# Attention's weighted sum with tokens in the partitions, and the softmax division moved behind it

**Profile.** How to read it: one execution, slowest core, us unless ns; L and a number is a source line. 1 busy time by engine, 2 the same in 40 slices (tenths; PEclk the granted TensorE clock), 3 DMA queues, 4 the chain that set the end, 5 groups by cost and what they waited for, 6 DMA issues and landing times.

```text
span 786.6 us, 14256 instructions
## 1 busy us (share of the span) xinstructions
PE 770.1 (98%) x5142; PEld 681.0 (87%) x5142; DVE 564.4 (72%) x1153; ACT 444.1 (56%) x878; POOL 396.1 (50%) x351
## 2 busy tenths in 40 slices
PE   7899999999999999999999999999999999999998
PEld 5678788888888888888998999999988998989997
DVE  7999999999999999994548735554447443473423
ACT  7998877778787777787555413442234322342210
POOL 6788965676767676766333203642145502563100
PEclk9999999999999999999999999999999999999999
DMA  8944587454646765546782012200212001300101
GB/s 313 366 129 137 210 293 245 164 184 162 240 170 216 245 211 201 205 150 239 241 271 92 1 46 89 81 1 1 80 55 81 1 28 55 107 28 1 55 1 67
DMA packets 57429, 107.37 MB, mean 136 GB/s; under 512 B 6032, under 2 KB 30736, under 8 KB 57360
## 3 DMA queue, kind: packets, MB, share of 16 engines
q1 hardware_dynamic: 57216, 106.40, 39.9%
q10 hardware_dynamic: 144, 0.07, 0.0%
HBM read 91.31 MB, written 15.14 MB: 135 GB/s over the span
## 4 chain that ended last, share of the span: by engine, by line
PE 86%; ACT 4%; POOL 4%; issue 3%; DVE 2%; DMA 2%; SPq 0%; ACTq 0%; POOLq 0%; DVEq 0%
PE ps L946 23%; PE ps L879 21%; PE ps L768 17%; PE ps L753 9%; PE ps L713 5%; PE ps L681 4%; PE ps L620 3%; PE ps L722 1%; POOL p_sb L1684 1%; ACT p_sb L1026 1%; PE ps L788 1%; DMA wo<-wo_d 1%; POOL p_sb L1690 1%; DMA w_raw<-moe_w_a_in 1%; PE ps L760 1%
## 5 line engine op out<-in xcount | busy, mean ns | idle before, releaser
L1432 DVE MAX8 m<-work 128x8 f32<-128x576 f32 x216 | 160.0, 808 | 0.0
L879 PE MATMUL ps<-x_hi,w_hi 128*128 128x256 f32 (+1 forms) x448 | 132.7, 296 | 0.2
L1782 POOL TENSOR_TENSOR u_sb<-u_sb,p_sb 128x256 f32<-128x256 f32 (+1 forms) x32 | 31.6, 988 | 161.0 <-DVE u_sb L1567 161.0
L946 PE MATMUL ps<-w_hi,h_lo 128*128 128x512 f32 x286 | 111.8, 391 | 0.0
L1438 DVE MATCH_REPLACE8 work<-m,work 128x576 f32<-128x576 f32 x144 | 111.7, 805 | 0.0
L946 PE MATMUL ps<-w_lo,h_hi 128*128 128x512 f32 x286 | 111.7, 390 | 0.0
L946 PE MATMUL ps<-w_hi,h_hi 128*128 128x512 f32 x286 | 111.5, 390 | 0.0
L1574 DVE TENSOR_TENSOR c_sb<-ps,p_sb 128x256 f32<-128x256 f32 (+1 forms) x32 | 14.7, 458 | 118.3 <-PE ps L879 118.3
L1684 POOL TENSOR_TENSOR p_sb<-s_sb,p_sb 128x576 f32<-128x576 f32 x54 | 76.2, 1433 | 30.9 <-ACT p_sb L1026 30.9
L879 PEld LDWEIGHTS ps<-x_hi,w_hi 128*128 128x128 f32 x448 | 84.4, 188 | 2.0 <-DVE u_sb L1554 0.3
L1187 ACT ACTIVATE h_hi<-c_sb 128x256 fp32r<-128x256 f32 (+1 forms) x32 | 14.3, 446 | 119.1 <-DVE c_sb L1574 119.1
(11 more groups left out here) (169 smaller groups left out, 2075.8 us busy)
## 6 DMA issues: line engine op xcount, KB each, us to landing
wo<-wo_d SPq DMA_DIRECT2D x96, 512.0 KB, 5.1
w_raw<-moe_w_in SPq DMA_DIRECT2D x32, 256.0 KB, 3.2
w_raw<-moe_w_in SPq DMA_DIRECT2D x16, 512.0 KB, 4.8
wo_d<-wo SPq DMA_DIRECT2D x12, 512.0 KB, 4.1
s_d<-s_ahead SPq DMA_DIRECT2D x7, 576.0 KB, 7.6
s_late<-s_d SPq DMA_DIRECT2D x7, 576.0 KB, 7.1
w_raw<-moe_w_a_in SPq DMA_DIRECT2D x4, 768.0 KB, 7.7
w_raw<-moe_w_b_in SPq DMA_DIRECT2D x4, 768.0 KB, 9.5
```

What stands on the lines that cost most here:

```text
L879: mm = nc.tensor.matmul(ps[:, bank, 0:NH[g]], w, x, start=first and c == n == 0, stop=last and c == HK - 1 and n == 2, skip_group_check=True)
L946: mm = nc.tensor.matmul(ps[:, DOWN_BANKS[j], 0:DM], h[:, f, tok], w[:, f, :], start=m == f == n == 0, stop=m == (FM - 2 if e == E - 1 and ...
L1432: nc.vector.max(m8[:, par, i, 8 * r:8 * r + 8], work[:, i, :]).then_inc(ve_top, 1)
```

**Old kernel.**

| what | value |
|---|---|
| time, median of 3 runs | 789.54 us (789.0 to 790.93) |
| time of the profiled execution | 788.49 us |
| its span | 786.6 us, 14256 instructions |
| TensorE matmul busy | 770.1 us (98%) |
| TensorE weight load busy | 681.0 us (87%), beside the matmuls |
| VectorE busy | 564.4 us (72%) |
| ScalarE busy | 444.1 us (56%) |
| GpSimd busy | 396.1 us (50%) |
| chain that ended last, by engine | TensorE 86%, ScalarE 4%, GpSimd 4%, VectorE 2% |
| granted TensorE clock | full in every slice |

**Computes.**

```python
scores = scale * np.matmul(q, k.transpose(0, 1, 3, 2))
kth = np.partition(scores, -top_k, axis=-1)[..., -top_k:-top_k + 1]
scores = np.where(scores >= kth, scores, -1000000000.0)
scores = scores - np.max(scores, axis=-1, keepdims=True)
attn = np.exp(scores)
attn = attn / (np.sum(attn, axis=-1, keepdims=True) + 1e-09)
attn_out = np.matmul(attn, v)
...
x = attn_out.transpose(0, 2, 1, 3).reshape(B * S, H * D)
x = (x @ w_a) * (x @ w_b) @ w_out
...
p = domain_probs / (domain_probs.sum(-1, keepdims=True) + 1e-09)
for e in range(E):
    out += p[:, e:e + 1] * (np.maximum(x @ w1[e], 0.0) @ w2[e])
```

**Change tried.** The transposed p becomes the stationary operand and v the moving one, so that the weighted sum has the tokens in the partitions. The products of the two heads go one after the other into two stretches of 64 columns of the bank, and the chunk that holds the last 64 keys of both heads is one product of 128 columns. ScalarE reads the sum from PSUM and multiplies each head by its reciprocals (`x_out`), and TensorE transposes it back into the same bank (`x_transpose`): in the first tile after each pair, later four at a time after each tile. The diagonals, the turned and spread reciprocals and the scaling of p on ScalarE and GpSimd go, the reciprocals are made for each pair in every tile, and `weighted_sum` of a pair waits for `x_out` of the pair before.

```diff
             def weighted_sum(n):
...
+                if n:
+                    pe.wait_ge(ac_xo, 2 * n)
                 pe.wait_ge(ac_pT, 2 * n + 2)
...
                 for tok, b in toks:
-                    for c in range(KC):
+                    for c in range(KC - 1):
                         for head in range(2):
-                            mm = nc.tensor.matmul(ps_x[head * D:(head + 1) * D, pr * P + tok.start:pr * P + tok.stop],
-                                                  v_sb[b][:, c, 2 * pr + head, :], pT[:, head if c < KC - 1 else 1, c, tok],
-                                                  start=c == 0, stop=c == KC - 1)
+                            first = pr * P + head * D
+                            nc.tensor.matmul(ps_x[tok, first:first + D], pT[:, head, c, tok], v_sb[b][:, c, 2 * pr + head, :],
+                                             start=c == head == 0, stop=False, skip_group_check=True)
+                    mm = nc.tensor.matmul(ps_x[tok, pr * P:(pr + 1) * P], pT[:, 1, KC - 1, tok], v_sb[b][:, KC - 1, 2 * pr:2 * pr + 2, :],
+                                          start=False, stop=True, skip_group_check=True)
                 mm.then_inc(pe_x, 1)
+
+            def x_transpose(first, last):
+                pe.wait_ge(ac_xo, 2 * last + 2)
+                for n in range(first, last + 1):
+                    cols = slice(n % PR * P, (n % PR + 1) * P)
+                    tr = nc.tensor.transpose(ps_x[:, cols], x_s[:, cols], ident[:])
+                tr.then_inc(pe_xt, 1)
...
             for n in range(LAG_AB, LAST + 1):
...
                 if n + 1 < NP and n + 1 not in HELD:
                     scores(n + 1)
...
+                if turned_tile(n) is not None:
+                    x_transpose(PR * turned_tile(n), PR * turned_tile(n) + PR - 1)
                 if sent_of(n) is not None:
                     send(sent_of(n))
...
-                if spread_tile(n + 1) is not None:
-                    pe.wait_ge(ac_pT, 2 * pair_of(n) + 2)
-                    inv_spread(spread_tile(n + 1))
                 if pair_of(n) is not None:
                     weighted_sum(pair_of(n))
...
             def p_transpose(n):
                 for head in range(2):
-                    if n < PR:
-                        pe.wait_ge(ac_d, 2 * n + head + 1)
-                    if n >= OLD * PR:
-                        pe.wait_ge((ac_m, po_m)[head], n - OLD * PR + 1)
                     pe.wait_ge(ac_e, 2 * n + head + 1)
...
-            def normalise(n):
-                h = 2 * (n % PR)
-                act.wait_ge(ve_den, summed(n))
-                copy(p_sb[:, 0, :], p_sb[:, 0, :], ACT.Copy, scale=x_inv0[:, h:h + 1]).then_inc(ac_m, 1)
...
+            def x_out(n):
+                t, pr = divmod(n, PR)
+                act.wait_ge(pe_x, n + 1)
                 act.wait_ge(ve_den, n + 1)
...
+                if t:
+                    act.wait_ge(pe_xt, PR + t - 1)
+                for h in (2 * pr, 2 * pr + 1):
+                    cols = slice(h * D, (h + 1) * D)
+                    copy(x_s[:, cols], ps_x[:, cols], ACT.Copy, scale=x_inv0[:, h:h + 1]).then_inc(ac_xo, 1)
...
             def x_hi(t):
-                if t < OLD:
-                    act.wait_ge(ve_xu, t)
-                else:
-                    act.wait_ge(pe_x, PR * (t + 1))
+                act.wait_ge(pe_xt, PR + t)
...
-            def normalise(n):
-                h = 2 * (n % PR) + 1
-                pool.wait_ge(ve_den, summed(n))
-                nc.gpsimd.tensor_scalar(p_sb[:, 1, :], p_sb[:, 1, :], x_inv0[:, h:h + 1], None, ALU.mult).then_inc(po_m, 1)
```

More of the change, by code:

```diff
@@ L86, in build @@
         xu = sb("xu", [P, DM])
-        diag = at("diag", [P, 2, P], F32, top[0])
         x2_out_sb = sb("x2_out_sb", [P, DK, P])
         inv_at = top[0]
-        inv_b = sb("inv_b", [P, DM])
+        x_s = sb("x_s", [P, DM])
         m8 = sb("m8", [P, 2, 2, TOP_K])
@@ L96, in build @@
         x_inv0 = sb("x_inv0", [P, H])
-        x_inv = sb("x_inv", [P, PR, P // PR])
-        invT = sb("invT", [P, P])
-        pick = sb("pick", [P, P])
         zero = sb("zero", [P, P])
@@ L246, in build @@
         pe_g, ac_g = sem("pe_g"), sem("ac_g")
-        pe_i, ac_i, po_pick, po_z = (sem(n) for n in ("pe_i", "ac_i", "po_pick", "po_z"))
+        pe_xt, ac_xo, po_z = (sem(n) for n in ("pe_xt", "ac_xo", "po_z"))
         pe_a, pe_b, pe_h, pe_w, pe_z = (sem(n) for n in ("pe_a", "pe_b", "pe_h", "pe_w", "pe_z"))
@@ L253, in build @@
         ac_xT, ac_a, ac_b, ac_h = (sem(n) for n in ("ac_xT", "ac_a", "ac_b", "ac_h"))
-        po_xT, ac_x0, ac_d, ac_n = (sem(n) for n in ("po_xT", "ac_x0", "ac_d", "ac_n"))
+        po_xT, ac_x0, ac_n = (sem(n) for n in ("po_xT", "ac_x0", "ac_n"))
         ac_w, ac_wo, ac_y, ac_z = (sem(n) for n in ("ac_w", "ac_wo", "ac_y", "ac_z"))
@@ L259, in build @@
         ac_h11, ac_h12, ac_h21, ac_h22 = (sem(n) for n in ("ac_h11", "ac_h12", "ac_h21", "ac_h22"))
-        ve_z, ve_top, ve_den, ve_xu, ve_xT, ve_pr = (sem(n) for n in ("ve_z", "ve_top", "ve_den", "ve_xu", "ve_xT", "ve_pr"))
+        ve_z, ve_top, ve_den, ve_xT, ve_pr = (sem(n) for n in ("ve_z", "ve_top", "ve_den", "ve_xT", "ve_pr"))
         ve_s, ve_acc = sem("ve_s"), sem("ve_acc")
@@ L269, in build @@
         po_w, po_wo, po_h, po_hl, po_w2 = (sem(n) for n in ("po_w", "po_wo", "po_h", "po_hl", "po_w2"))
-        ac_m, po_m = sem("ac_m"), sem("po_m")
         TOPN = 14
@@ L352, in pair_of, with turned_tile @@
             return unit(n - 1)
-        def scaled_tile(n):
+        def turned_tile(n):
             return (n - PR - 1) // PR if n % PR == 1 and 1 <= (n - PR - 1) // PR < NT else None
[L357 to L367, removed]
+        EARLY = 3
         def late(n):
-            return OLD * PR < n <= NP
+            return EARLY * PR < n <= NP
         def finished_tile(n):
@@ L665, in scores_near, with p_transpose @@
                 mm.then_inc(pe_g, 1)
-            def p_transpose(n, t):
+            def p_transpose(n):
                 for head in range(2):
-                    if n < PR:
-                        pe.wait_ge(ac_d, 2 * n + head + 1)
-                    if n >= OLD * PR:
-                        pe.wait_ge((ac_m, po_m)[head], n - OLD * PR + 1)
                     pe.wait_ge(ac_e, 2 * n + head + 1)
@@ L676, in p_transpose @@
                     for c in range(KC - 1):
-                        out, keys = ps_pT[head][:, c * P:(c + 1) * P], p_row[:, first + c * P:first + (c + 1) * P]
-                        if n < PR:
-                            tr = nc.tensor.matmul(out, keys, diag[:, head, :], start=True, stop=True)
-                        else:
[L681 to L690, removed]
+                        tr = nc.tensor.transpose(ps_pT[head][:, c * P:(c + 1) * P], p_row[:, first + c * P:first + (c + 1) * P], ident[:])
+                    if head:
+                        tr = nc.tensor.transpose(ps_pT[1][:, (KC - 1) * P:KC * P], p_row[:, S - KL:S + KL], ident[:])
                     tr.then_inc(pe_pT, 1)
@@ L696, in weighted_sum @@
                     pe.wait_ge(ld_v[0], 48)
-                    pe.wait_ge(ve_z, 4)
+                    pe.wait_ge(ve_z, 3)
                     pe.wait_ge(ac_t, 8)
@@ L720, in h_transpose @@
                 pe.wait_ge(ac_b, copied(u))
+                if u == PR - 1:
+                    pe.wait_ge(ac_h, 2 * u)
                 for c in range(FC):
@@ L723, in h_transpose @@
                 tr.then_inc(pe_h, 1)
[L725 to L736, removed]
             def send(u):
@@ L813, in first_slot @@
                         zeros(ps_y[:, FS:FS + P], FILL[n], n <= 2)
-                    p_transpose(n - 1, None)
+                    p_transpose(n - 1)
                     if n < LAG_AB - 1:
@@ L819, in first_slot @@
                         scores(n + 2)
+                        x_transpose(n - 1, n - 1)
                 if n >= 2:
                     partial(n - 2)
+                if n == LAG_AB - 1:
+                    x_transpose(n - 1, n - 1)
             for n in range(LAG_AB):
@@ L826, in _ @@
                 m, u = units_of(n)[-1] if units_of(n) else None, turned_unit(n)
-                if spread_tile(n) is not None:
-                    pe.wait_ge(ac_i, 2 * spread_tile(n))
                 if n + 1 < NP and n + 1 not in HELD:
                     scores(n + 1)
-                if u is not None and n <= OLD * PR and n != 2 * PR:
+                if u is not None and n <= EARLY * PR and n != 2 * PR:
                     h_transpose(u)
+                if turned_tile(n) is not None:
+                    x_transpose(PR * turned_tile(n), PR * turned_tile(n) + PR - 1)
                 if sent_of(n) is not None:
                     send(sent_of(n))
-                if n > OLD * PR:
+                if n > EARLY * PR:
                     h_transpose(u)
@@ L853, in _ @@
                 if pair_of(n) is not None:
-                    p_transpose(pair_of(n), spread_tile(n + 1))
```

(139 more changed lines are left out.)

**Outcome.** The edit cost 4.0% of the run time.

The kernel became slower: 821.25 us, median of 4 runs (817.99 to 824.14), against 789.27 us before (788.70 to 790.93). The ratio is 1.040, with a 95% interval of 1.0357 to 1.0444, so 32 us more. The profiled execution took 820.51 us; its span is 818.5 us.

What follows compares the result with a forecast made beforehand. TensorE, in lock step with VectorE, was to become the slower: 28 slots x 0.88 = 25 us, less 2.5 us of reciprocals and some 4 us of room, about +18 us, giving 807 us (788 to 816).

Steps and rivals of the forecast that it cites:

- TensorE and VectorE in lock step: Slots from 280 to 340 us: VectorE busy 60.00 and TensorE 59.70 us of 60, so added TensorE work lengthens the kernel.
- The price of a load: Weighted sum on TensorE: 18 instructions with 128-column loads at 112 ns, 2.0 us, about 0.75 us more for each pair.
- The way to the other side: Weighted sum: if a full load costs only 68 ns, it stays at 1.2 us and the kernel takes 787 us.
- What was added for the turning, less what was taken off: Later slots: one more transpose a pair, about 0.13 us, against reciprocals' 2.5 us and some 4 us of room.
- 2.5 us of reciprocals gone: Turning and spreading of the reciprocals, which the change removes: an estimated 2.5 us taken off the added time.
- 4 us of room: Room left on TensorE: some 4 us of the added work taken off the sum.
- the first two tiles: Slots before the 28 counted: no added time; the first tile's diagonals become transposes where TensorE waits anyway.

**Why the prediction was right in direction and too small.**

The main cause is the weight load of the new weighted sum. Each instruction of it loads 128 columns of the transposed p, one after the other over the whole array, at about 108 ns, while before two heads of 64 columns each loaded and ran side by side, at 62 ns an instruction. A pair's sum went from about 1.25 us to between 1.9 and 2.2 us, and the 36 pairs from 45.66 us to 77.36. With the same products cut into 64-token halves that alternate between the two halves of the array, the changed kernel takes 792.53 us in place of 821.25, with 789.26 before. And the kernel before, with nothing changed but that each load of its weighted sum was widened to 128 columns, took 829.30 us.

**TensorE and VectorE in lock step, so that more work on TensorE lands on the path: right.** Between 280 and 340 us VectorE's busy time fell from 60.00 to 55.21 us and TensorE has no gap; with the alternating halves VectorE is busy 59.96 us there again. Freeing ScalarE and GpSimd gave nothing that shows, as forecast, though GpSimd has 13 us less to do in that stretch.

**The price of a load, 107 to 120 ns for 128 columns, as the pace of the sum: right.** The instructions take 108 ns with 64 moving columns, 106 ns when only 32 are moved, and 60 ns when 64 columns are loaded and 64 moved. The Trainium skill, "TensorE: Matmul & The Clock Gate", section "LDWEIGHTS (loading the stationary operand)", gives the number of columns / 1.2 in ns, which is 107 ns for 128; the trace agrees. The same page says in "The mechanism" that loads overlap matmuls in flight only when the row group differs, though it also has loads into a background weight buffer pulled ahead of them. Had no load overlapped here, moving fewer columns would have shortened the sums, and it did not (1.70 us for 16 instructions against 1.73), so for this stream the measurement decides.

**The way to the other side, a full load at 68 ns: wrong.** It was drawn from the 34 ns of the half-wide products in the split tile (the one whose tokens belong to two batches), as if a load of twice the columns cost twice that. Those 34 ns hold because two loads go side by side in the two halves of the columns. With the same half-wide loads one half after the other, as the changed kernel has them in the split tile, an instruction takes 60 ns. The Trainium skill, "TensorEngine Tiling (Array Packing)", section "Key Properties", says that tiles can load and multiply in parallel; the 36 ns an instruction of the alternating halves agree.

**What was added for the turning, less what was taken off: some 3 us too favourable.** I set some 3.6 us of transposes in the later slots against 2.5 us of reciprocals gone and 4 us of room. Neither credit was worked out from a row, and TensorE's 0.30 us of idle time in 60 between 280 and 340 us would have given a room of about 1.4 us over the 28 slots, as an estimate. With the alternating halves the whole rest of the change costs 792.53 - 789.26 = 3.3 us, of which the weighted sums themselves are 48.71 - 45.66 = 3.05 us. So turning, ScalarE's scaling and what they replace come out about even, with no gain left over. Not each was measured by itself.

**The step that failed: the first two tiles, which the sum put at nothing.** It counted only the 28 slots behind them, at +18 us. For the diagonal products of the first tile, which become transposes, it said that TensorE waits there anyway; for the longer weighted sums of these eight pairs it gave no reason. The later slots cost some 21 us (19.2 us by the start of the last sum), which is near. But the ninth pair's sum already started 10.85 us later than in the kernel before, for these reasons:

- The longer weighted sums lie in the chain in these tiles too, though TensorE has gaps there. In the first tile ScalarE reads each sum before it goes on to the exponentials, and the next p, its transpose and the next sum all follow from these. Up to 110 us ScalarE waited 7.6 us for sums to end, 6.2 us when zero products kept the clock full, and 0.5 us with the alternating halves. The lag before the ninth pair was 10.85, 6.26 and 0.86 us in these three.
- TensorE's clock fell in the first tile. The eight transposes take 0.87 us where the diagonal products took 1.88, so they did not only fill a wait: TensorE idled up to 3.1 us for ScalarE's copies where it had idled about 1 us, and the granted clock went from full to 0.50 (1.2 GHz) for 6.8 us. With zero products in the gaps of these slots the clock stayed at full and the kernel took 815.35 us, 5.9 us less. Between the two profiles, whose last sums start 4.7 us apart, some 2.8 us are the clock. That the transposes alone bring the clock down is not shown: the kernel with alternating halves has them as well and kept the full clock in its profile.
- In the profiled execution the first sum starts 2.78 us late, against 1.04 us with the zero products. The lateness builds up before the first sum: the first 16 score products took 2.97 us (2.21 before), and ScalarE waited 1.01 and 1.36 us for expert weights that were still on their way from memory. With 32 moving columns and the same order of work the first sum starts 0.35 us earlier than before, so this part varies from run to run. Why the loads came late stays open.

With the lag of the first two tiles at full clock counted, the forecast of 807 us would have been some 813, inside my range, which ended at 816. The outcome lies above it by about what the zero products took back.

**What to carry to other kernels.**

In a stream like this one, halving the moving columns of an fp32 product saves nothing once the load of its stationary operand is the longer of the two, as here at 108 ns for 128 columns against 64 or 32 moved; count loaded columns before streamed ones when the operands are swapped. If the output may be split, let two half-wide loads alternate between the two halves of the columns: it turned 2.1 us into 1.3 us for the same sum. Even so the kernel stayed 3.3 us behind the old form, which had its two heads side by side already. And where work that looks like filler in a waiting slot is taken out, look at the granted clock of the next microseconds before counting it as free.

**What the runs showed of the hardware that was not expected.**

- The order of instructions decides whether half-wide loads overlap: the same 36 instructions took 2.17 us with all of one half first, and 1.30 us alternating.
- An fp32 instruction over the full array has the same pace for 32, 64 and 128 moving columns within a tenth: 106, 108 and 116 ns.
- The clock is not set by one idle spell alone. The run with alternating halves also idled 2.49 and 1.76 us in the first tile and kept the full clock in its profiled execution, while some of its other runs show a mean of 0.996 or 0.998; the changed kernel showed 0.987 to 0.996. The kernel before lost clock as well in 4 of the 20 executions measured beside the experiments; the two with 0.995 and 0.996 took 792.7 us, some 3.3 us more than its median.
